# A gated linear scan with two feed-forward stages: the squares of the decays summed on GpSimd, and the rough factor kept in PSUM

### What is the reference?

```python
def _attn_ref(q, k, v, a_re, a_im):
    mag = np.sqrt(a_re * a_re + a_im * a_im)
    scale = np.minimum(mag, 0.999) / (mag + 1e-06)
    a_re_n, a_im_n = (a_re * scale, a_im * scale)
    for t in range(S):
        ar, ai = (a_re_n[:, :, t, :, None], a_im_n[:, :, t, :, None])
        new_re = ar * S_re - ai * S_im
        new_im = ar * S_im + ai * S_re
        kv = np.einsum('bhd,bhe->bhde', k[:, :, t], v[:, :, t])
        S_re, S_im = (new_re + kv, new_im)
        y[:, :, t] = np.einsum('bhd,bhde->bhe', q[:, :, t], S_re)
    return y
# reference: x = attention rows -> _moe_ref(x) -> _moe2_ref(x)
```

### Which lines change?

GpSimd adds the squares of the second, third and fourth piece with a plain addition; VectorE keeps the sum of the first. The small constant that was added with the sum is now the bias of ScalarE's root. VectorE squares the third piece right after the first piece's sum and then does the four scalings without a break. ScalarE writes the rough inverse to PSUM, into one of two buffers of three banks each, and VectorE refines it there; the third and fourth inverse wait until the piece two before has been scaled. The PSUM tensors are one allocation of six banks, and one semaphore of GpSimd's running products serves for two.

```diff
+        floor2_bias = sb("floor2_bias", [P, 1])
...
+        wide_bank = ctx.enter_context(nc.psum_tensor("wide_bank", [P, 6, 512], fp32))
+        bank += [wide_bank[:, i, :] for i in range(6)]
+        twin = [wide_bank[:, 2 * i:2 * i + 2, :] for i in range(2)]
+        pair = wide_bank[:, 4:6, :]
+        factor = [wide_bank[:, 3 * i:3 * i + 3, :].rearrange("p k w -> p (k w)")[:, 0:PW] for i in range(2)]
...
@@ GpSimd
+            for p in range(1, NPC):
+                if p == 2:
+                    pool.wait_ge(s["norm2_squares"], 4)
+                else:
+                    pool.wait_ge(s["squares_ready"], p + 1)
+                pool.tensor_tensor(MAG[:, p, 0], MAG[:, p, 0], MAG[:, p, 1], ALU.add).then_inc(s["norm2_summed"], 1)
+
             pool.wait_ge(s["a_scaled"], NPC)
...
@@ ScalarE
             def magnitude(p):
-                act.wait_ge(s["norm2_ready"], p + 1)
-                act.activation(MAG[:, p, 1], MAG[:, p, 0], ACT.Sqrt).then_inc(s["mag_ready"], 1)
+                if p == 0:
+                    act.wait_ge(s["norm2_ready"], 2)
+                else:
+                    act.wait_ge(s["norm2_summed"], p)
+                act.activation(MAG[:, p, 1], MAG[:, p, 0], ACT.Sqrt, bias=floor2_bias[:, 0:1]).then_inc(s["mag_ready"], 1)
...
             def inverse(p):
                 act.wait_ge(s["log_done"], p + 1)
-                act.activation(MAG[:, p, 0], MAG[:, p, 0], ACT.Exp, scale=-1.0).then_inc(s["mag_inverse"], 1)
+                if p >= 2:
+                    act.wait_ge(s["a_scaled"], p - 1)
+                act.activation(factor[p % 2], MAG[:, p, 0], ACT.Exp, scale=-1.0).then_inc(s["mag_inverse"], 1)
...
@@ VectorE
-            def norm2(p):
+            def squares(p):
                 dve.wait_ge(a_loaded[p], 32)
-                if p % 2 == 1:
-                    dve.wait_ge(s["squares_ready"], p + 1)
-                else:
-                    for half in range(2):
-                        link(dve.tensor_tensor(steps(MAG[:, p, half]), part(RAW[:, half], p),
-                                               part(RAW[:, half], p), ALU.mult))
-                dve.scalar_tensor_tensor(out=MAG[:, p, 0], in0=MAG[:, p, 0], scalar=TINY,
-                                         in1=MAG[:, p, 1], op0=ALU.add, op1=ALU.add)\
-                   .then_inc(s["norm2_ready"], 1)
+                for half in range(2):
+                    dve.tensor_tensor(steps(MAG[:, p, half]), part(RAW[:, half], p), part(RAW[:, half], p), ALU.mult)\
+                       .then_inc(s["norm2_squares"], 1)
 
             def scale_a(p):
-                u, m, t = MAG[:, p, 0], MAG[:, p, 1], MAG[:, p, 2]
+                u, m, t = factor[p % 2], MAG[:, p, 1], MAG[:, p, 2]
...
-            for p in range(NPC - 1):
-                norm2(p)
-            scale_a(0)
-            scale_a(1)
-            norm2(NPC - 1)
-            scale_a(2)
-            scale_a(3)
+            dve.memset(floor2_bias[:], TINY).then_inc(s["norm2_ready"], 1)
+            squares(0)
+            dve.wait_ge(s["norm2_squares"], 2)
+            dve.tensor_tensor(MAG[:, 0, 0], MAG[:, 0, 0], MAG[:, 0, 1], ALU.add).then_inc(s["norm2_ready"], 1)
+            squares(2)
+            for p in range(NPC):
+                scale_a(p)
             dve.wait_ge(s["a_scaled"], NPC)
```

More of the change, by code:

```diff
@@ L273, in gated_scan_moe_glu_kernel @@
         bank = [ctx.enter_context(nc.psum_tensor(f"bank{i}", [P, 512], fp32)) for i in range(2)]
-        twin = [ctx.enter_context(nc.psum_tensor(f"twin{i}", [P, 2, 512], fp32)) for i in range(2)]
-        pair = ctx.enter_context(nc.psum_tensor("pair", [P, 2, 512], fp32))
-        bank += [t[:, i, :] for t in twin + [pair] for i in range(2)]
+        wide_bank = ctx.enter_context(nc.psum_tensor("wide_bank", [P, 6, 512], fp32))
[3 more added lines that the diff above has]
+        factor = [wide_bank[:, 3 * i:3 * i + 3, :].rearrange("p k w -> p (k w)")[:, 0:PW] for i in range(2)]
         DV = 36
         x_at = [t.rearrange("p k w -> p (k w)")[:, 0:2 * NB * DV].rearrange("p (n r d) -> p n r d", n=NB, r=2)
-                for t in (twin[0][:], twin[1][:], pair[:])]
+                for t in (twin[0], twin[1], pair)]
         by_block = A.rearrange("p (n j) r d -> p n j r d", j=JB)
-        names = """consts_ready y_cleared v_loaded v_turned v_evac v_scored v_ready small_loaded squares_ready norm2_ready mag_ready log_done mag_inverse vec_chain
+        names = """consts_ready y_cleared v_loaded v_turned v_evac v_scored v_ready small_loaded squares_ready norm2_ready norm2_squares norm2_summed mag_ready log_done mag_inverse vec_chain
             inv_summed inv_ready
-            a_scaled prefix_prod prefix_done block_end x_put rest_prod rest_done q_scaled q_scaled_last k_half k_scaled inv_squares q_turned q_evac k_turned k_evac k_evac_late
+            a_scaled prefix_prod prefix_done block_end x_put rest_done q_scaled q_scaled_last k_half k_scaled inv_squares q_turned q_evac k_turned k_evac k_evac_late
             ends_ready ends_stored min_ready min_turned safe_ready
@@ L484, in _ @@
                     pool.tensor_tensor(rest[i], x, y[:, :, i:i + 1].broadcast_to([P, NB, 2, D - DV]), ALU.mult)\
-                        .then_inc(s["rest_prod"], 1)
-                pool.wait_ge(s["rest_prod"], 2 * j + 2)
+                        .then_inc(s["rest_done"], 1)
+                pool.wait_ge(s["rest_done"], 4 * j + 2)
                 pool.tensor_tensor(x[:, :, 0], rest[0][:, :, 0], rest[1][:, :, 1], ALU.subtract)\
@@ L490, in _ @@
                     .then_inc(s["rest_done"], 1)
-                pool.wait_ge(s["rest_done"], 2 * j + 2)
+                pool.wait_ge(s["rest_done"], 4 * j + 4)
             for p in range(NPC - 1):
@@ L975, in _ @@
                 dve.wait_ge(s["prefix_done"], j * 2 + 2)
-            dve.wait_ge(s["rest_done"], 2 * (JB - 1))
+            dve.wait_ge(s["rest_done"], 4 * (JB - 1))
             def inv_sum(p):
```

### What does the profiler show before the change?

How to read it: one execution, slowest core, us unless ns; L and a number is a source line. 1 busy time by engine, 2 the same in 40 slices (tenths; PEclk the granted TensorE clock), 3 DMA queues, 4 the chain that set the end, 5 groups by cost and what they waited for, 6 DMA issues and landing times.

```text
span 602.5 us, 10048 instructions
## 1 busy us (share of the span) xinstructions
PE 511.0 (85%) x3888; PEld 496.4 (82%) x3888; DVE 380.9 (63%) x723; ACT 268.6 (45%) x526; POOL 100.4 (17%) x108
## 2 busy tenths in 40 slices
PE   0009945367999958999999999999999999999998
PEld 0009935356899937999999999999999999999997
DVE  4999999995888675888988775633135123502320
ACT  4935354494333444665776674551136014502320
POOL 2009364001000013117710020411100100010000
PEclk9999996689999967999999999999999999999999
DMA  8991000236966147777998645201000000000001
GB/s 317 350 199 39 1 1 0 82 146 180 244 135 148 52 128 256 244 240 195 278 340 258 236 155 182 79 5 49 28 1 0 14 27 0 1 27 14 1 1 39
DMA packets 63293, 70.73 MB, mean 117 GB/s; under 512 B 34976, under 2 KB 52768, under 8 KB 62736
## 3 DMA queue, kind: packets, MB, share of 16 engines
q1 hardware_dynamic: 57392, 59.87, 34.2%
q0 software_dynamic: 2880, 7.30, 4.1%
q10 hardware_dynamic: 2976, 2.96, 1.4%
HBM read 55.89 MB, written 14.22 MB: 116 GB/s over the span
## 4 chain that ended last, share of the span: by engine, by line
PE 71%; DVE 21%; DMA 4%; issue 3%; ACT 1%; SPq 0%; DVEq 0%; POOL 0%; POOLq 0%
PE twin L1701 30%; PE pair L1791 12%; PE twin L1745 11%; PE bank L1701 5%; DVE arena L925 2%; DVE arena L1021 2%; DVE arena L924 2%; DVE pair L1023 2%; DVE arena L1005 2%; PE bank L1568 1%; DVE arena L946 1%; PE twin L1587 1%; DMA arena<-in_a_im_dram 1%; DVE pair L970 1%; DVE arena L968 1%
## 5 line engine op out<-in xcount | busy, mean ns | idle before, releaser
L1446 DVE TENSOR_TENSOR HF<-arena,twin 128x384 f32<-128x384 f32 x48 | 26.6, 554 | 91.1 <-PE twin L1701 86.7
L884 ACT ACTIVATE arena<-twin 128x384 f32<-128x384 f32 x48 | 23.6, 492 | 134.6 <-PE twin L1701 134.5
L1701 PE MATMUL twin<-XNT,WG 128*128 128x384 f32 x432 | 82.9, 335 | 0.0
L1701 PE MATMUL twin<-XNT,WV 128*128 128x384 f32 x432 | 82.6, 334 | 0.0
L1701 PEld LDWEIGHTS twin<-XNT,WV 128*128 128x128 f32 x432 | 75.6, 188 | 0.0
L1791 PE MATMUL pair<-WO,HT 128*128 128x384 f32 x432 | 75.5, 334 | 0.0
L1701 PEld LDWEIGHTS twin<-XNT,WG 128*128 128x128 f32 x432 | 75.4, 188 | 0.1
L1791 PEld LDWEIGHTS pair<-WO,HT 128*128 128x128 f32 x432 | 74.9, 188 | 0.0
L1745 PE MATMUL twin<-W,HT 128*128 128x384 f32 (+1 forms) x384 | 69.2, 338 | 0.0
L1745 PEld LDWEIGHTS twin<-W,HT 128*128 128x128 f32 (+1 forms) x384 | 66.3, 181 | 0.2
L1493 PE MATMUL bank<-ident,arena 96*104 96x96 f32 x64 | 13.8, 371 | 44.4 <-DMA arena<-in_moe_w_gate_dram 43.5
(11 more groups left out here) (221 smaller groups left out, 952.6 us busy)
## 6 DMA issues: line engine op xcount, KB each, us to landing
S<-in_moe_w_dram SPq DMA_DIRECT2D x32, 768.0 KB, 7.0
kh_scratch<-arena SPq DMA_DIRECT2D x4, 1152.0 KB, 4.2
arena<-kh_scratch SPq DMA_DIRECT2D x6, 576.0 KB, 5.6
arena<-decay_scratch SPq DMA_DIRECT2D x14, 192.0 KB, 5.8
arena<-in_a_re_dram SPq DMA_DIRECT2D x4, 576.0 KB, 7.3
arena<-in_a_im_dram SPq DMA_DIRECT2D x4, 576.0 KB, 8.5
arena<-in_q_dram SPq DMA_DIRECT2D x4, 576.0 KB, 13.5
arena<-in_k_dram SPq DMA_DIRECT2D x4, 576.0 KB, 17.0
```

The source lines that it names most:

```text
L884: act.activation(SG[:, f % 2, :], bank[2 + f % 2][:, 0:TB], ACT.Silu)\
L1446: dve.tensor_tensor(HF[:, f % 2, :], SG[:, f % 2, :], bank[4 + f % 2][:, 0:TB], ALU.mult)\
L1701: last = pe.matmul(to, l, r, start=(n == 0), stop=(n == len(steps) - 1))
```

### What were the times without the change?

| what | value |
|---|---|
| median of 3 runs | 604.69 us |
| profiled execution, own time | 604.29 us |
| its span in the profile | 602.5 us |
| PE busy | 511.0 us (85%) |
| DVE (VectorE) busy | 380.9 us (63%) |
| ACT (ScalarE) busy | 268.6 us (45%) |
| POOL (GpSimd) busy | 100.4 us (17%) |
| chain that ended last | PE 71%, DVE 21%, DMA 4%, issue 3%, ACT 1% |

### What was expected?

VectorE was taken to bound the first 45.5 us from 24.2 us on. A 2.2 us slip from the collision less 1.3 us for a removed sum made 0.9 us later: 605.2 us, range 603.3 to 606.8.

### Faster or slower?

About level: a run takes 0.31% less time than it did.

The changed kernel takes 603.18 us (median of 20 runs), the kernel before 604.26 us in 20 runs beside it. The ratio is 0.9969, with a 95% interval of 0.9957 to 0.9982: 1.9 us faster (604.26 x 0.0031), with an interval of 1.1 to 2.6 us. That is within half a per cent, and the sign is not the forecast one. The two medians lie only 1.1 us apart, because the changed kernel's single times fall into two groups (near 601.5 and near 603.3 us) and its median lies in the upper one; the two means lie 1.8 us apart.

What follows compares the result with a forecast made beforehand.

Steps and rivals of the forecast that it cites:

- the direction of the sum: Over the first 45.5 us: 2.2 us of slip less 1.3 us saved, so 0.9 us later.
- VectorE as the bound of the head from 24.2 us on: In the first 45.5 us, VectorE sets the pace from its start on the second piece at 24.2 us.
- a removed sum worth 1.3 us: VectorE's sum at 30.84 us, between the second and fourth scalings, is removed: 1.3 us comes off the end.
- The third piece landed near 13 us: Load of the third piece, expected near 13 us after the first two at 6.40 and 9.82 us.
- The collision of GpSimd's sum of the second piece with VectorE's squares of the third: GpSimd's sum, begun at 12.04 us, makes VectorE's squares wait and run from 15.5 to 18.2 us.
- a sum to be four times the 0.91 us of a product of 288 elements: Each sum moved to GpSimd was to take some 3.5 us.
- ScalarE's root of the third piece slip by 2.2 us: The root, begun at 19.3 us before, waits for a sum ending near 21.5; VectorE's 24.2 us start slips as much.
- 18.2 and 3.5 us: Forecast end of VectorE's squares of the third piece, and forecast length of one GpSimd sum.
- Reading the factor from PSUM costs nothing and leaves GpSimd alone: VectorE's refining reads the factor from PSUM at no time cost, without disturbing GpSimd's reads.
- The 608.5 us: Strongest opposite case: GpSimd's sums also hold up VectorE's refining, some 3 us each; slower by over 0.5% had chance 0.06.

### Why was the prediction wrong?

The prediction was no change that matters, 605.2 us in a range of 603.3 to 606.8. The kernel took 603.18 us beside 604.26 before, 1.9 us less by the ratio (1.1 to 2.6). "Head" stands for the first 45 us, in which VectorE scales the four pieces of the decays, and "gather" for GpSimd's fetch of the experts' rows by their indices. That the time stays within half a per cent was right; the direction of the sum and the range were not.

- **The main cause was not in the sum.** Most of the gain, some 1.4 us, comes from GpSimd's instruction fetches. The change makes GpSimd's program three instructions longer. A fetch stood between the indices and the first gather of rows, 175 us after the changed code; with the change it stands at 96 us, beside a long product of GpSimd. The wait there went from 3.01 to 0.68 us. Three meaningless memsets in the kernel before brought the wait to 0.68 us and the ratio to 0.9976 (0.9957 to 0.9996), which is 1.4 us of 604.1 (0.2 to 2.6). The changed kernel with three memsets moved away from GpSimd had 2.92 us again and a ratio of 0.9995 (0.9975 to 1.0015), so some 0.3 us of its gain were left. The prediction followed the work of the head and never asked what the added instructions do to the code behind them. The Trainium skill, "Runtime: NRT & Kernel Launch", section "Instruction fetch mechanics", says that an engine's instructions come in blocks by DMA, and calls the cost of a block's boundary mostly hidden; on this chain it was not, with 2.3 us of difference in the wait.
- **Not all of those 2.3 us came through.** In the kernel before, the first rows were ready for TensorE 3.4 us after the gather had started (224.05 to 227.47 us). With the spare memsets it was 5.6 us (221.87 to 227.44), so the first rows came no sooner. From the indices to the experts' products it took 12.2 us before (220.75 to 232.95) and 11.2 us with the spare memsets (220.89 to 232.12), but also only 11.0 us in the changed kernel with three memsets moved away (221.84 to 232.88), where the wait was long. From the end of the head to the experts' products it took 187.4 and 187.8 us in the two traces with the long wait, and 185.8 to 187.3 us in the six with the short one; from there to the end all eight took 369.4 to 369.9 us. So the gain of 1.4 us rests on the many runs, and not on this pair of traces; which of the gathers carries it is open.
- **VectorE as the bound of the head from 24.2 us on, and a removed sum worth 1.3 us: right.** The last scaling ends at 45.1 instead of 45.5 us: 1.3 us won, 0.9 lost. The third piece landed near 13 us, as forecast.
- **The collision of GpSimd's sum of the second piece with VectorE's squares of the third: right in kind, mis-sized.** This is the step of the sum that failed. VectorE did wait GpSimd out, and its squares took 4.29 us instead of 2.74. The prediction took a sum to be four times the 0.91 us of a product of 288 elements, 3.5 us, and so had ScalarE's root of the third piece slip by 2.2 us, and VectorE's second scaling as much. (By its own terms, 18.2 and 3.5 us, the slip would have been 2.4.) A sum measured 2.6 us, the root slipped by 0.8 us and the second scaling by 0.9. The 0.91 us was a mean that held two products held up by VectorE; the twelve others took 0.79. With the sum of the second piece back on VectorE, the squares took 2.62 us and the second scaling began 0.6 us sooner, counted from ScalarE's squares of the second piece. So the collision cost 0.6 us, and the rest of the slip is mostly that of ScalarE's three roots ahead of it, which took 3.6 us there with the bias, and 3.4 in the kernel before; the prediction put this at nothing. A slip of 0.9 in place of 2.2 turns a head that ends 0.9 us later into one that ends 0.4 us sooner. That alone would have made the forecast 603.9 us (an estimate, 604.3 less 0.4), faster and still inside its range. The Trainium skill, "GPSIMD Engine Reference", section "Elementwise — side-by-side cycle accounting", has 4,497 ns for such an addition of 2,048 elements; an estimate in proportion is 2.5 us for 1,152, which the trace's 2.6 us bears out.
- **Reading the factor from PSUM costs nothing and leaves GpSimd alone: right.** The refining stayed at 1.35 us beside the sums. With the factor back in SBUF it took up to 3.76 us, the head ended at 48.6 us, and the kernel took 606.83 us. The 608.5 us that the prediction gave for such meetings came without a working. By the Trainium skill, "SBUF — State Buffer", section "Who interferes with whom", a VectorE instruction with two SBUF inputs and a GpSimd instruction that reads SBUF exclude one another, each for its whole length; the trace agrees, as an instruction of 1.36 us, begun at 18.62 us, ended 1.2 us after the sum did (21.05 us).
- **The two parts add up within their intervals.** 0.4 us of head and 1.4 us of wait are 1.8, where 1.9 was measured (1.1 to 2.6), and 2.5 (1.5 to 3.4) when the changed kernel was run again. That the head's 0.4 us reach the end was not resolved: with them undone by a spare product the kernel still took 602.08 us (ratio 0.9958), no slower than the changed kernel beside it.

What stays open: the profile does not say which engine a queue of instruction fetches serves. That the fetch in question is GpSimd's is concluded from its coming and going with the length of GpSimd's program, and from its place: 1.2 to 1.3 us after GpSimd begins its long product, or 1.2 us after the indices release GpSimd.

### What carries over to other kernels?

When a change adds or removes instructions on an engine, look at that engine's unexplained waits ("issue") far behind the changed code as well, before the result is put down to the change; a control with as many empty instructions in the same place tells the two apart. A wait for instructions on a chain that sets the end can be moved off it by a few instructions more, as here by two or three. To let GpSimd add beside VectorE, give VectorE one of its two sources from PSUM, and place GpSimd's work where VectorE does not read SBUF twice.

### What was not expected of the hardware?

- Three instructions more on GpSimd brought a wait of 3.0 us in front of its first gather to 0.7 us, and the whole time down by 1.4 us (0.2 to 2.6); three fewer brought it back to 2.9 us. The fetch that moved went from 222 to 96 us.
- GpSimd's time does not grow by the element as its small products suggest: a product of 288 elements with a broadcast source took 0.79 us where nothing held it up (2.7 ns an element) and 0.91 on average, a plain addition of 1,152 took 2.61 to 2.63 us (2.3 ns an element). Whether the size or the broadcast source makes the difference was not tested; a product of 2,304 elements with a broadcast source took 6.18 us, again 2.7 ns an element.
- ScalarE's root of 1,152 elements took 1.24 us with a bias from a tile and 1.15 without.
- One and the same kernel, at the same place at 150 us, came 1.7 us later to its indices (222.21 instead of 220.46 us) when TensorE's granted clock sank to 0.78 of full speed for some microseconds, and was 0.5 us ahead at the experts' products (231.74 against 232.26 us).
